# Sign planes, operand copies and transfer order at the beginning of a hashed-attention and expert-layer kernel

### What does this kernel compute?

```python
q_bits = (einsum('bhsd,dk->bhsk', q, proj) > 0)     # B,H,S,D = 2,8,768,64; proj is 64 x 6
k_bits = (einsum('bhsd,dk->bhsk', k, proj) > 0)
mask = q_bucket[..., :, None] == k_bucket[..., None, :]      # bucket = the 6 bits as a number
scores = where(mask, q @ k.T / sqrt(D), -1e9)
attn = softmax(scores)                              # sum + 1e-9
x = (attn @ v) reshaped to 1536 x 512
x = sum_e p[:, e] * (relu(x @ w1[e]) @ w2[e])       # 4 experts, 512 -> 1024 -> 512
h = x @ w_in; s = h * softmax(h)
out = (layernorm(s) * g_ln) @ w_out
```

### What was edited?

The signed projection is formed on VectorE by one multiplication with a tile of signs (-1, 0, +1), which GpSimd fills by memsets in a buffer that is free at this time; the rounding and the rest of the planes move to VectorE too. TensorE waits for `plane_hi` alone, the six passes have another order, and `plane_lo` is waited for at the fourth pass. The operands of the first head are copied by ScalarE, GpSimd and VectorE instead of by DMA. The DMA moves of the second head's operands are issued as soon as each source is there, ahead of the loads of the next q and k. GpSimd's zeroing of the mask rows and its identity matrix now follow the sign memsets.

```diff
-            plane = sb("plane", [P, 2, P], F32, att)
+            plane = sb("plane", [P, 8, 32], F32, att)
+            plane_sign = rec_wide[:, 0:2 * P].rearrange("p (a c) -> p a c", a=8)
 ...
 # SyncE (DMA issue)
             load_v(0)
+            sp.wait_ge(q_rounded, 1)
+            move(q_hihi[1][0:D, :], q_hi[own_half(1), :], 1)
+            move(q_hihi[1][D:P, :], q_hi[own_half(1), :], 1)
             sp.wait_ge(k_rounded, 1)
-            move(k_himask[0][0:D, :], k_hi[0:D, :], 0)
-            move(k_hilo[0][0:D, :], k_hi[0:D, :], 0)
+            move(k_himask[1][own_half(1), :], k_hi[own_half(1), :], 1)
+            move(k_hilo[1][0:D, :], k_hi[own_half(1), :], 1)
+            sp.wait_ge(q_prepared, 1)
+            move(q_lomask[1][own_half(1), :], q_lo[own_half(1), :], 1)
             sp.wait_ge(k_prepared, 1)
-            move(k_hilo[0][D:P, :], k_lo[0:D, :], 0)
-            sp.wait_ge(q_prepared, 1)
+            move(k_hilo[1][D:P, :], k_lo[own_half(1), :], 1)
             load_k(1)
             load_q(1)
-            move_k(1)
-            move_q(1)
             sp.wait_ge(masks_zeroed, 4)
             move_masks(0, 1)
 ...
 # GpSimd
-            gp.memset(plane[:], 0.0).then_inc(plane_step, 1)
+            gp.memset(plane_sign, 0.0).then_inc(sign_step, 1)
 ...
-            gp.wait_ge(bits_in, 32)
-            (8 tensor_scalar into plane, then plane_hi by round_to, then plane_lo by a subtraction)
+            for s in range(2):
+                gp.wait_ge(sign_step, 1 + 2 * s)
+                for sign, first in ((-1.0, 0), (1.0, BITS)):
+                    gp.memset(plane_sign[own_half(s), s:s + 7:6, first:first + BITS], sign).then_inc(sign_step, 1)
 ...
+            gp.wait_ge(q_prepared, 1)
+            gp.tensor_scalar(q_lomask[0][0:D, :], f32(q_lo[0:D, :]), 1.0, 1.0, ALU.mult, ALU.mult).then_inc(ops_in[0], 16)
 ...
 # ScalarE
             act.activation(k_hi[:], k_raw[:], ACT.Copy).then_inc(k_rounded, 1)
+            act.wait_ge(k_rounded, 1)
+            act.activation(k_himask[0][0:D, :], f32(k_hi[0:D, :]), ACT.Copy).then_inc(ops_in[0], 16)
+            act.activation(k_hilo[0][0:D, :], f32(k_hi[0:D, :]), ACT.Copy).then_inc(ops_in[0], 16)
             act.wait_ge(q_rounded, 1)
             for half in range(2):
-                act.dma_start(f32(q_hihi[0][half * D:(half + 1) * D, :]), f32(q_hi[0:D, :])).then_inc(ops_in[0], 16)
-            act.wait_ge(q_prepared, 1)
-            act.dma_start(f32(q_lomask[0][0:D, :]), f32(q_lo[0:D, :])).then_inc(ops_in[0], 16)
+                act.activation(q_hihi[0][own_half(half), :], f32(q_hi[0:D, :]), ACT.Copy).then_inc(ops_in[0], 16)
 ...
 # VectorE, between q_lo and k_lo
+            dve.wait_ge(bits_in, 32)
+            dve.wait_ge(sign_step, 5)
+            dve.tensor_tensor(plane[:], proj_raw[:, D:D + 32]..., plane_sign, ALU.mult).then_inc(plane_built, 1)
+            dve.wait_ge(plane_built, 1)
+            dve.tensor_copy(plane_hi..., plane...).then_inc(plane_hi_done, 1)
+            dve.wait_ge(plane_hi_done, 1)
+            dve.tensor_tensor(plane_lo..., plane..., f32(plane_hi[:])..., ALU.subtract).then_inc(plane_lo_done, 1)
             dve.wait_ge(k_rounded, 1)
             dve.tensor_tensor(k_lo[:], k_raw[:], f32(k_hi[:]), ALU.subtract).then_inc(k_prepared, 1)
-            dve.wait_ge(bits_in, 32)
+            dve.wait_ge(k_prepared, 1)
+            dve.tensor_copy(k_hilo[0][D:P, :], f32(k_lo[0:D, :])).then_inc(ops_in[0], 16)
 ...
 # TensorE
-                passes = ((plane_hi, 0, q_hi, None), (plane_lo, 0, q_hi, None), (plane_hi, 1, k_hi, None),
-                          (plane_lo, 1, k_hi, None), (plane_hi, 0, q_lo, q_prepared), (plane_hi, 1, k_lo, k_prepared))
+                passes = ((plane_hi, 0, q_hi, q_rounded), (plane_hi, 1, k_hi, k_rounded), (plane_hi, 0, q_lo, q_prepared),
+                          (plane_lo, 0, q_hi, q_rounded), (plane_lo, 1, k_hi, k_rounded), (plane_hi, 1, k_lo, k_prepared))
 ...
+                    if i == 0 and m == 3:
+                        pe.wait_ge(plane_lo_done, 1)
 ...
-            pe.wait_ge(plane_done, 1)
+            pe.wait_ge(plane_hi_done, 1)
             bit_sums(0)
```

More of the change, by code:

```diff
@@ L212, in build @@
         masks_zeroed = sem("masks_zeroed")
-        plane_step = sem("plane_step")
-        plane_done = sem("plane_done")
+        sign_step = sem("sign_step")
+        plane_built = sem("plane_built")
+        plane_hi_done = sem("plane_hi_done")
+        plane_lo_done = sem("plane_lo_done")
         low_step = sem("low_step")
@@ L453, in _ @@
             gp.wait_ge(low_step, 7)
-            gp.wait_ge(bits_in, 32)
-            gp.wait_ge(plane_step, 1)
             for s in range(2):
[L457 to L470, removed]
+                gp.wait_ge(sign_step, 1 + 2 * s)
+                for sign, first in ((-1.0, 0), (1.0, BITS)):
+                    gp.memset(plane_sign[own_half(s), s:s + 7:6, first:first + BITS], sign).then_inc(sign_step, 1)
+            gp.wait_ge(sign_step, 5)
             for s in range(2):
@@ L800, in _ @@
                                      op1=ALU.subtract).then_inc(q_prepared, 1)
+            dve.wait_ge(bits_in, 32)
+            dve.wait_ge(sign_step, 5)
+            dve.tensor_tensor(plane[:], proj_raw[:, D:D + 32].unsqueeze(1).to_broadcast([P, 8, 32]), plane_sign,
+                              ALU.mult).then_inc(plane_built, 1)
+            dve.wait_ge(plane_built, 1)
+            dve.tensor_copy(plane_hi[:].rearrange("p a c -> p (a c)"), plane[:].rearrange("p a c -> p (a c)")).then_inc(plane_hi_done, 1)
+            dve.wait_ge(plane_hi_done, 1)
+            dve.tensor_tensor(plane_lo[:].rearrange("p a c -> p (a c)"), plane[:].rearrange("p a c -> p (a c)"),
+                              f32(plane_hi[:]).rearrange("p a c -> p (a c)"), ALU.subtract).then_inc(plane_lo_done, 1)
             dve.wait_ge(k_rounded, 1)
             dve.tensor_tensor(k_lo[:], k_raw[:], f32(k_hi[:]), ALU.subtract).then_inc(k_prepared, 1)
-            dve.wait_ge(bits_in, 32)
+            dve.wait_ge(k_prepared, 1)
+            dve.tensor_copy(k_hilo[0][D:P, :], f32(k_lo[0:D, :])).then_inc(ops_in[0], 16)
             dve.tensor_scalar(bit_size[:], bit_tab[:, 2:3], MISMATCH, bit_tab[:, 3:4], ALU.mult, ALU.add).then_inc(size_done, 1)
@@ L991, in bit_sums @@
                     pe.wait_ge(slot_taken, r - 1)
-                passes = ((plane_hi, 0, q_hi, None), (plane_lo, 0, q_hi, None), (plane_hi, 1, k_hi, None),
-                          (plane_lo, 1, k_hi, None), (plane_hi, 0, q_lo, q_prepared), (plane_hi, 1, k_lo, k_prepared))
-                pe.wait_ge(q_rounded, i + 1)
-                pe.wait_ge(k_rounded, i + 1)
+                passes = ((plane_hi, 0, q_hi, q_rounded), (plane_hi, 1, k_hi, k_rounded), (plane_hi, 0, q_lo, q_prepared),
+                          (plane_lo, 0, q_hi, q_rounded), (plane_lo, 1, k_hi, k_rounded), (plane_hi, 1, k_lo, k_prepared))
                 for m, (plane_part, side, source, ready) in enumerate(passes):
-                    if ready is not None:
-                        pe.wait_ge(ready, i + 1)
+                    pe.wait_ge(ready, i + 1)
+                    if i == 0 and m == 3:
+                        pe.wait_ge(plane_lo_done, 1)
                     for c in range(2):
```

### What did one profiled run look like?

The page is one execution under the profiler, slowest core; times in us unless marked ns, Lnnn a source line. Parts: engine busy times, 40 slices in busy tenths (PEclk is TensorE's granted clock), DMA queues, the critical chain, the costliest instruction groups (busy, mean ns, idle before and its releaser), DMA issues.

```text
span 904.7 us, 12922 instructions
## 1 busy us (share of the span) xinstructions
PE 887.8 (98%) x4416; PEld 764.1 (84%) x4416; DVE 375.0 (41%) x731; ACT 283.2 (31%) x585; POOL 371.2 (41%) x371
## 2 busy tenths in 40 slices
PE   4999999999999999999999999999999999999998
PEld 3999999999888888888888888888888888888886
DVE  3888898889412121212121202112121212855563
ACT  2888898889411111111110101010101111332232
POOL 4477664662572046602067402076310288411110
PEclk9999999999999999999999999999999999999999
DMA  8767678654340003200003100012100022000001
GB/s 234 177 180 168 184 192 213 180 140 101 92 186 0 0 3 104 79 0 0 0 24 100 61 0 0 0 46 93 46 0 0 0 70 70 12 24 12 24 24 47
DMA packets 25642, 65.23 MB, mean 72 GB/s; under 512 B 5536, under 2 KB 7712, under 8 KB 25480
## 3 DMA queue, kind: packets, MB, share of 16 engines
q1 hardware_dynamic: 23304, 59.12, 22.6%
q10 hardware_dynamic: 2304, 5.70, 2.6%
HBM read 36.80 MB, written 3.31 MB: 44 GB/s over the span
## 4 chain that ended last, share of the span: by engine, by line
PE 97%; DVE 1%; issue 1%; POOL 0%; ACT 0%; SPq 0%; DMA 0%; DVEq 0%; ACTq 0%; POOLq 0%
PE bank L1081 10%; PE bank L1095 10%; PE bank L1082 10%; PE bank L1094 10%; PE bank L1083 10%; PE bank L1096 10%; PE bank L1039 8%; PE bank L1016 7%; PE bank L1027 7%; PE bank L1114 2%; PE bank L1148 2%; PE bank L1116 2%; PE bank L1115 2%; PE bank L1146 2%; PE bank L1147 2%; PE bank L1000 2%
## 5 line engine op out<-in xcount | busy, mean ns | idle before, releaser
L892 DVE SCALAR_TENSOR_TENSOR g_lo<-bank,g_hi 128x512 fp32r<-128x512 f32 x96 | 66.4, 692 | 344.2 <-ACT g_hi L732 344.2
L732 ACT ACTIVATE g_hi<-bank 128x512 fp32r<-128x512 f32 x96 | 57.4, 598 | 456.8 <-PE bank L1083 456.8
L564 POOL TENSOR_TENSOR y_acc<-y_acc,y_part 128x512 f32<-128x512 f32 x48 | 61.0, 1304 | 269.0 <-DVE y_part L898 269.0
L829 DVE TENSOR_TENSOR pt_lo<-bank,pt_hi 128x384 fp32r<-128x384 f32 x192 | 97.3, 549 | 2.6 <-ACT pt_hi L668 2.6
L822 DVE TENSOR_SCALAR_CACHE_REDUCE masked<-bank 128x768 f32<-128x768 f32 x96 | 91.7, 956 | 15.8 <-PE bank L1016 9.5
L659 ACT ACTIVATE prob<-masked,row_min 128x768 f32<-128x768 f32 x96 | 90.2, 940 | 10.0 <-issue 5.2
L668 ACT ACTIVATE pt_hi<-bank 128x384 fp32r<-128x384 f32 x192 | 84.0, 491 | 27.5 <-PE bank L1027 27.5
L1027 PE MATMUL bank<-ident,prob 128*128 128x128 f32 x576 | 79.3, 272 | 1.2 <-DVE pt_lo L829 0.9
L1081 PE MATMUL bank<-x_hi,wa_hi 128*128 x192 | 74.8, 389 | 0.0
L1082 PE MATMUL bank<-x_lo,wa_hi 128*128 x192 | 74.7, 389 | 0.0
L1083 PE MATMUL bank<-x_hi,wa_lo 128*128 x192 | 74.7, 389 | 0.0
(11 more groups left out here) (137 smaller groups left out, 1677.2 us busy)
## 6 DMA issues: line engine op xcount, KB each, us to landing
w_raw<-weights_in SPq DMA_DIRECT2D x40, 512.0 KB, 3.4
q_hihi<-q_hi SPq DMA_DIRECT2D x30, 192.0 KB, 3.9
k_raw<-k_t SPq DMA_DIRECT2D x8, 384.0 KB, 5.2
v_raw<-v_in SPq DMA_DIRECT2D x8, 384.0 KB, 5.1
k_himask<-k_hi SPq DMA_DIRECT2D x16, 192.0 KB, 4.5
k_hilo<-k_hi SPq DMA_DIRECT2D x16, 192.0 KB, 4.8
k_hilo<-k_lo SPq DMA_DIRECT2D x16, 192.0 KB, 4.9
rec_wide<-rec_rows SPq DMA_DIRECT2D x16, 192.0 KB, 3.4
```

Of the source, the lines that this page charges most:

```text
L829: dve.tensor_tensor(pt_lo[:, m % PT, :], turned(m), f32(pt_hi[:, m % PT, :]), ALU.subtract).then_inc(pt_lo_done, 1)
```

### What were the times without the change?

| | before |
|---|---|
| time of the profiled execution | 906.8 us |
| its span | 904.7 us |
| TensorE busy | 887.8 us (98%) |
| VectorE busy | 375.0 us (41%) |
| ScalarE busy | 283.2 us (31%) |
| GpSimd busy | 371.2 us (41%) |
| share of the chain that ended last: TensorE / VectorE / issue | 97% / 1% / 1% |

### What happened to the run time?

Run time stayed within half a per cent, down by 0.29%.

With the change the kernel takes 903.83 us (median of 9 runs, 902.85 to 906.1) against 906.53 us before (9 runs, 906.2 to 907.14). The ratio is 0.9971, with a 95% interval of 0.9961 to 0.9981: 2.7 us less.

What follows compares the result with a forecast made beforehand. It took one serial chain to bound the first 16 us and TensorE to be busy from 26 us on; an earlier TensorE start gave 906.4 - 3.0 = 903.4 us, range 901.6 to 905.0.

Steps and rivals of the forecast that it cites:

- a shift of 3.0 us: Kernel start: TensorE starts at about 6.35 us instead of 9.35, and the end moves from 906.4 to 903.4 us.
- The main cause: First 16 us: one serial chain binds, with TensorE idle before it; replacing GpSimd's 3.6 us of planes gains 3.0 us.
- the planes alone make the gain: Planes on VectorE give the whole 3.0 us, since TensorE is always busy from 26 us and an earlier start ends earlier.
- The start of TensorE: First bit sums: VectorE, free at 5.46 us, starts at about 5.68, so TensorE starts at about 6.35 instead of 9.35.
- The sizes of the new operations: Planes on VectorE: the product takes an estimated 0.35 us and the rounding 0.2 to 0.35 us.
- The other terms: Before the first scores: passes take 4.2 us, k_lo ends at 7.7 us, copies precede mask rows done near 12.7 us.
- The clock: First scores: TensorE's clock, 0.64 on average, could give back about 1.5 us or gain about 1 us more.
- The forecast's risk that slow matmuls last longer and give time back: First scores: if TensorE's clock falls for longer or rises later, about 1.5 us is given back.

### Why was the prediction right, and where its reason was short?

The forecast was 903.4 us by a shift of 3.0 us; the kernel took 903.83 us against 906.53. The interval of the ratio makes the gain 1.7 to 3.5 us, so the times alone do not tell 2.7 from 3.0. The main cause is what it named: TensorE has nothing to do until the sign planes are there, and with them on VectorE it starts at 6.95 us instead of 9.35. After that TensorE is nearly always busy, and from 30 us on its waits are the same in both profiles (0.7 and 0.6 us), so the lead goes through to the end: first scores 2.66 us earlier, the second pair's last bit-sum pass 2.73 us earlier, the whole span 2.9 us shorter. With the planes left on GpSimd, and the copies, the moves and the pass order as in the change, the kernel took 907.7 us against 906.62, no less than before.

**The step that failed is that the planes alone make the gain.** The prediction put the whole 3.0 us on them, because TensorE is busy from 26 us on and so whatever starts earlier should end earlier; of the transfers it said only that the second head's are earlier and none is left behind. With the planes early, the new pass order and all transfers as before, the kernel took 906.27 us against 906.62, ratio 1.000 (0.9991 to 1.0009). The scores did start at 12.77 us, 3.11 us earlier than before. Of these, 0.8 us went because the score matmuls were slow for longer, for a reason that is open, and then TensorE stood for 1.59 us in the second pair's bit sums, waiting for a q_lo that GpSimd had at 27.55 us, because GpSimd may overwrite the split q and k only when the second head's transfers, the last of which landed near 21.2 us, have read them. In the kernel before this gate had 2.05 us in hand; a shift of 2.4 to 3 us uses that up. The timeline of the kernel before showed it: q_lo ready at 26.78 us, needed at 28.83. Looking only at what ended each of TensorE's waits hid it, since TensorE did not wait there yet. That the change held what opens this gate was luck as far as the prediction goes: its sum would have been the same without the copies.

**The first head's copies by engines were enough to open the gate; the new order of the moves was not needed.** With the copies on the engines and the moves put back behind the next loads, the kernel took 903.93 us, the same as the whole change. With six transfers fewer ahead of them the second head's last moves were issued at 11.91 us instead of 13.98, and GpSimd could begin at 17.55 us instead of 21.40, so 2.1 us of the 3.85 come from the earlier issue and the rest from a faster landing: the moves that SyncE issued up to 22 us took 4.5 to 5.3 us to land (the medians of their kinds) instead of 4.9 to 6.2. Whether the new order of the moves would have opened the gate without the copies was not tried. Three of those six had been issued by ScalarE, whose queue took 15.0% of the time of the 16 DMA engines from 4 to 22 us, beside 80.8% for SyncE's; how much these three alone slowed the rest was not separated. That both queues drew on the same engines agrees with the Trainium skill, "DMA: Bandwidth & Descriptors", section "Issuing engines are not separate DMA queues": transfers issued by several engines run on the same 16 DMA engines and interleave.

**The new order of passes adds to the same wait.** It needs q_lo at the third pass instead of the fifth, two passes of 0.35 us sooner, so the 2.05 us in hand become about 1.4 us (an estimate). In the kernel with early planes, the new order and the old transfers GpSimd also began 0.77 us later than before (21.40 against 20.63). With early planes, transfers as before and the old order for the later pairs, the kernel took 905.44 us beside 907.05 before (ratio 0.9989, interval 0.9980 to 0.9998), and its weight load waited 0.47 us. So the early planes alone are worth something, about 1 us by this ratio, where q_lo is needed late; the moves also landed 0.7 us sooner in that execution, so the order's own share is not settled. In the change this costs nothing, as q_lo is there 4.8 us ahead.

**The start of TensorE was mis-sized by 0.6 us.** Forecast 6.35 us, measured 6.95 in the profile of the change. The forecast took VectorE to be free at 5.46 us; in that execution its rounding of q took 1.15 us instead of 0.56, beside GpSimd's zeroing, and ended late. The sizes of the new operations were fair: 0.42 us for the product (estimate 0.35) and 0.32 for the rounding (0.2 to 0.35). In the four other profiled kernels with early planes q was rounded in 0.56 to 0.62 us, and TensorE started at 6.11 to 6.38 us, about as forecast. The earlier start does not show in the median: with GpSimd's zeroing held back TensorE started at 6.11 us in the profile, and the kernel took 904.01 us.

**The other terms held.** The passes took 3.97 us (4.2 forecast), k_lo came at 9.02 us instead of 7.7 but still ahead of its pass at 10.31, and all copies were there before the mask rows. **The clock did not take part in the difference** between the two profiles: its fall during the first scores was there before and after, with a mean of 0.64 over stretches of equal length. The forecast's risk that slow matmuls last longer and give time back did come up, in the kernel with early planes and old transfers, where it cost 0.8 us.

### What carries over to other kernels?

When a chain at the start is cut by some microseconds, look for everything that is only just in time behind it: for each later use on the bounding engine, compare when the operand was ready with when it was needed, and count what is in hand against the shift. A wait that the profile does not show yet can take most of the gain (here 1.9 of 3.11 us). And when half a change is worth nothing, try the halves together before dropping either: here the early planes with the new pass order gave 0.35 us, within the noise, the copies and moves alone gave nothing, and all together gave 2.7 us.

### What did the runs show of the hardware?

VectorE and GpSimd can hold each other up for whole instructions, and in the cases below the one that began first won. Beside the same zeroing, the rounding of q took 1.15 us when a memset of GpSimd had begun 0.01 us before it, and 0.56 us when it had begun 0.07 us ahead of the memset, which then took 1.16 us instead of 0.73. It does not take a large operation: one of 12 columns took 1.28 us instead of 0.17 behind a GpSimd subtraction of 1.28 us. Not every pair does so: a VectorE operation on 768 columns of PSUM took 0.96 us in the changed kernel (at 17.14 us) while GpSimd subtracted, the same as in the kernel before (at 16.96 us) while GpSimd was idle. The Trainium skill, "SBUF — State Buffer", section "Who interferes with whom", says that the two share a pair of ports, that with VectorE in one of its two-port modes, which it says `tensor_scalar` can enter, whoever issues first "gets the shared pair for the whole instruction", and that the other is blocked; these numbers agree, and all three held-up operations stood against a `tensor_scalar` of VectorE or were one. The starts lay only 0.01 to 0.08 us apart, so a shift elsewhere in the program can decide who waits: in the kernel with the planes left on GpSimd it cost TensorE 1.03 us near the end of attention.

The granted clock alone did not tell when matmuls were slow. Here are two windows of the kernel before, and one of the kernel with early planes and old transfers (stretch, its length, then the busy us of PE, PEld, DVE, ACT and POOL, granted clock, DMA share, GB/s):

```profile
9.30:13.60 4.30, 4.21 (x12) 3.70 (x12) 0.00 (x0) 0.00 (x0) 3.88 (x9) 1.00 1.01 221
...
17.90:20.40 2.50, 2.42 (x8) 2.42 (x8) 1.64 (x5) 1.95 (x4) 0.00 (x0) 0.50 0.73 177
...
12.70:18.30 5.60, 5.53 (x17) 4.85 (x17) 2.90 (x6) 2.12 (x5) 0.00 (x0) 1.00 1.01 261
```

In the profile before it reads 1.00 from 9.3 to 13.6 us, where a pair of matmuls of 384 columns started every 0.64 us, the same spacing as in the stretch from 17.9 to 20.4 us, where it reads 0.50 (of 2.4 GHz, the 1.2 GHz level); from 26 us on, at 1.00, they start every 0.35 us. TensorE had been idle until 9.35 us. The third window reads 1.00 too, with pairs mostly 0.64 us apart. Why the row reads 1.00 in these stretches was not tried.
